# Who casts the gated tile: ScalarE and VectorE in place of VectorE and GpSimd, and a third relu buffer

### What does this kernel compute?

```python
state = alpha[:, :, t, :, None] * state + einsum('bhd,bhde', k[:, :, t], v[:, :, t])
y[:, :, t] = einsum('bhd,bhde->bhe', q[:, :, t], state)        # for t in range(S)

h = maximum(x @ w_in, 0)                                       # x: y, heads side by side
conv_out = sum(conv_w[k] * hp[:, k:k + S, :] for k in range(3))  # hp: h, padded by one row each side
x = (h * sigmoid(conv_out)) @ w_out

xn = (x - mean(x)) / sqrt(var(x) + 1e-6) * g_ln
out = x + maximum(xn @ w_ch1, 0) @ w_ch2
```

### What does the change do?

`h` gets a third buffer, indexed by the tile's number over all windows, and the relu's wait is for the gate product three tiles back. The cast of the gated tile to `g_hi` goes from VectorE to ScalarE, behind the sigmoid of the same tile; the subtraction that makes `g_lo` goes from GpSimd to VectorE. The staging tile `small` for the taps and gains (used once at the start) becomes a part of `k_row`.

```diff
+    NH = 3
-        small = sb("small", [NSM, P])
+        small = k_row[0:NSM, 0:P]
-        h = sb("h", [P, 2, HP_COLS])
+        h = sb("h", [P, NH, HP_COLS])
 # GpSimd
-                    elif what == "gate":
-                        pool.wait_ge(ghi_done, tiles1(g, n + 1))
-                        nc.gpsimd.tensor_tensor(g_lo[:, n % LAG, :], cv[:, n % LAG, :], g_hi[:, n % LAG, :].bitcast(F32),
-                                                ALU.subtract).then_inc(glo_done, 1)
 # ScalarE
                         act.wait_ge(h_done, tiles1(g, n + 1))
-                        act.wait_ge(g_done, tiles1(g, max(n - 1, 0)))
+                        act.wait_ge(g_done, max(tiles1(g, n + 1 - NH), 0))
...
-                        nc.scalar.activation(h[:, n % 2, 1:W + 2], ps_h[n % 2][:, w:w + W + 1], ACT.Relu).then_inc(h_copied, 1)
+                        nc.scalar.activation(h[:, tiles1(g, n) % NH, 1:W + 2], ps_h[n % 2][:, w:w + W + 1], ACT.Relu).then_inc(h_copied, 1)
...
                     elif what == "gate":
                         act.wait_ge(taps_done, 2 * tiles1(g, n) + 2)
                         nc.scalar.activation(cv[:, n % LAG, :], cv[:, n % LAG, :], ACT.Sigmoid).then_inc(gate_done, 1)
+                        act.wait_ge(g_done, tiles1(g, n + 1))
+                        if n >= LAG:
+                            act.wait_ge(acc1_done, tiles1(g, n - LAG + 1))
+                        nc.scalar.activation(g_hi[:, n % LAG, :], cv[:, n % LAG, :], ACT.Copy).then_inc(ghi_done, 1)
 # VectorE
                         dve.wait_ge(gate_done, tiles1(g, n + 1))
-                        nc.vector.tensor_tensor(cv[:, n % LAG, :], h[:, n % 2, 1 + w:1 + w + W], cv[:, n % LAG, :], ALU.mult).then_inc(g_done, 1)
-                        dve.wait_ge(g_done, tiles1(g, n + 1))
-                        if n >= LAG:
-                            dve.wait_ge(acc1_done, tiles1(g, n - LAG + 1))
-                        nc.vector.tensor_copy(g_hi[:, n % LAG, :], cv[:, n % LAG, :]).then_inc(ghi_done, 1)
+                        nc.vector.tensor_tensor(cv[:, n % LAG, :], h[:, tiles1(g, n) % NH, 1 + w:1 + w + W], cv[:, n % LAG, :], ALU.mult).then_inc(g_done, 1)
+                        dve.wait_ge(ghi_done, tiles1(g, n + 1))
+                        nc.vector.tensor_tensor(g_lo[:, n % LAG, :], cv[:, n % LAG, :], g_hi[:, n % LAG, :].bitcast(F32),
+                                                ALU.subtract).then_inc(glo_done, 1)
```

More of the change, by code:

```diff
@@ L465, in run @@
                         w = g % NW
-                        nc.scalar.activation(h[:, n % 2, 1:W + 2], ps_h[n % 2][:, w:w + W + 1], ACT.Relu).then_inc(h_copied, 1)
+                        nc.scalar.activation(h[:, tiles1(g, n) % NH, 1:W + 2], ps_h[n % 2][:, w:w + W + 1], ACT.Relu).then_inc(h_copied, 1)
                         act.wait_ge(h_copied, tiles1(g, n + 1))
                         act.wait_ge(glo_done, tiles1(g, max(n - LAG + 1, 0)))
-                        nc.scalar.activation(cv[:, n % LAG, :], h[:, n % 2, 1 + w:1 + w + W], ACT.Copy,
+                        nc.scalar.activation(cv[:, n % LAG, :], h[:, tiles1(g, n) % NH, 1 + w:1 + w + W], ACT.Copy,
                                              scale=taps[:, 1, n:n + 1]).then_inc(tap1_done, 1)
@@ L499, in run @@
                         act.dma_start(out[g // NW:g // NW + 1, o:o + P, :].rearrange("b s c -> s (b c)"), xrows[:, n, :]).then_inc(stored, 16)
-            act.dma_start(small[0:TAPS * FT1, :], conv_w.rearrange("k (t p) -> (k t) p", p=P)).then_inc(s_small, 16)
-            act.dma_start(small[TAPS * FT1:NSM, :], g_ln.rearrange("(t p) -> t p", p=P)).then_inc(s_small, 16)
+            act.dma_start(k_row[0:TAPS * FT1, 0:P], conv_w.rearrange("k (t p) -> (k t) p", p=P)).then_inc(s_small, 16)
+            act.dma_start(k_row[TAPS * FT1:NSM, 0:P], g_ln.rearrange("(t p) -> t p", p=P)).then_inc(s_small, 16)
             act.wait_ge(a_loaded[0], 16)
@@ L593, in run @@
                                 dve.wait_ge(taps_done, 2 * tiles1(g, n) + 1)
-                            nc.vector.scalar_tensor_tensor(out=cv[:, n % LAG, :], in0=h[:, n % 2, w + tap:w + tap + W],
+                            nc.vector.scalar_tensor_tensor(out=cv[:, n % LAG, :], in0=h[:, tiles1(g, n) % NH, w + tap:w + tap + W],
                                                            scalar=taps[:, tap, n:n + 1], in1=cv[:, n % LAG, :],
@@ L839, in turn_small @@
                 pe.wait_ge(s_small, 32)
-                pe.transpose(bank[6][:, 0:NSM], small[:, :], ident[0:NSM, 0:NSM]).then_inc(small_turned, 1)
+                pe.transpose(bank[6][:, 0:NSM], small, ident[0:NSM, 0:NSM]).then_inc(small_turned, 1)
             def run(g, plan):
```

### What did one profiled run look like?

One profiled execution on the slowest core, in us unless ns is written; L12 is line 12 of the kernel. 1 busy time (PEld: TensorE's weight loads), 2 busy tenths in 40 slices (PEclk: granted clock), 3 DMA queues, 4 the chain that ended last, 5 costly groups with the idle time before them and its releaser, 6 DMA issues.

```text
span 722.8 us, 12776 instructions
## 1 busy us (share of the span) xinstructions
PE 668.5 (92%) x5309; PEld 627.6 (87%) x5309; DVE 431.6 (60%) x815; ACT 238.3 (33%) x479; POOL 150.8 (21%) x172
## 2 busy tenths in 40 slices
PE   6775799999999989999899989999899999999897
PEld 5555679998899989999799989999799988999797
DVE  6976855576575665656465774746556664526432
ACT  3325542225422343215422344124422244114411
POOL 3445830103110130102210031102301032102200
PEclk9889799999999999999999999999999999999999
DMA  6746202230022301211022300223022200000000
GB/s 160 185 116 154 88 1 44 46 77 0 2 45 45 76 1 35 55 36 43 1 46 45 77 0 2 45 44 77 1 44 46 66 1 12 1 1 34 0 1 34
DMA packets 109379, 32.29 MB, mean 45 GB/s; under 512 B 100591, under 2 KB 108554, under 8 KB 109322
## 3 DMA queue, kind: packets, MB, share of 16 engines
q1 hardware_dynamic: 99840, 18.88, 13.2%
q10 hardware_dynamic: 9482, 12.60, 5.3%
HBM read 26.75 MB, written 4.72 MB: 44 GB/s over the span
## 4 chain that ended last, share of the span: by engine, by line
PE 74%; DVE 14%; ACT 5%; issue 3%; DMA 2%; ACTq 0%; DVEq 0%
PE bank L796 7%; PE bank L821 7%; PE bank L797 7%; PE bank L802 7%; PE bank L816 7%; PE bank L817 7%; DVE cv L594 5%; PE bank L769 4%; PE bank L774 3%; DVE cv L601 3%; PE bank L676 3%; PE bank L770 3%; PE bank L699 3%; PE bank L709 2%; ACT cv L470 2%
## 5 line engine op out<-in xcount | busy, mean ns | idle before, releaser
L621 DVE SCALAR_TENSOR_TENSOR g_lo<-bank,g_hi 128x384 fp32r<-128x384 f32 x96 | 52.7, 549 | 140.1 <-ACT g_hi L495 140.1
L594 DVE SCALAR_TENSOR_TENSOR cv<-h,small_t,cv 128x384 f32<-128x384 f32 x128 | 83.9, 660 | 63.3 <-ACT cv L470 56.6
L400 POOL TENSOR_TENSOR g_lo<-cv,g_hi 128x384 fp32r<-128x384 f32 x64 | 67.5, 1055 | 254.8 <-DVE g_hi L605 254.8
L495 ACT ACTIVATE g_hi<-bank 128x384 fp32r<-128x384 f32 x96 | 47.2, 492 | 216.6 <-PE bank L802 216.6
L796 PE MATMUL bank<-x_hi,w_ch_hi 128*128 128x384 f32 x288 | 102.1, 354 | 0.6 <-ACT x_hi L478 0.6
L816 PE MATMUL bank<-w_ch_hi,g_hi 128*128 128x384 f32 x288 | 97.8, 340 | 0.0
L797 PE MATMUL bank<-x_hi,w_ch_lo 128*128 128x384 f32 x288 | 97.4, 338 | 0.0
L817 PE MATMUL bank<-w_ch_lo,g_hi 128*128 128x384 f32 x288 | 96.7, 336 | 0.0
L769 PE MATMUL bank<-g_hi,w_out_hi 128*128 128x384 f32 x192 | 68.9, 359 | 29.8 <-DVE g_hi L605 29.8
L570 DVE RECIPROCAL k_hat<-decay 128x128 f32<-128x128 f32 x96 | 83.6, 917 | 2.1 <-PE bank L685 1.8
L395 POOL TENSOR_SCALAR_AFFINE_SELECT sc<-sc 128x512 f32<-128x512 f32 x48 | 29.3, 635 | 228.6 <-ACT sc L448 228.6
(11 more groups left out here) (84 smaller groups left out, 1163.6 us busy)
## 6 DMA issues: line engine op xcount, KB each, us to landing
a_in<-in_alpha_dram SPq DMA_DIRECT2D x24, 192.0 KB, 4.3
k_in<-in_k_dram SPq DMA_DIRECT2D x24, 192.0 KB, 2.7
q_in<-in_q_dram SPq DMA_DIRECT2D x24, 192.0 KB, 3.4
v_in<-in_v_dram SPq DMA_DIRECT2D x24, 192.0 KB, 3.5
scratch<-in_moe_w_ch_dram ACTq DMA_DIRECT2D x12, 384.0 KB, 3.4
out_dram<-scratch ACTq DMA_DIRECT2D x24, 192.0 KB, 3.5
scratch<-in_moe_w_in_dram ACTq DMA_DIRECT2D x6, 256.0 KB, 5.2
scratch<-in_moe_w_out_dram ACTq DMA_DIRECT2D x4, 384.0 KB, 3.4
```

The costliest lines, as they stand in the source:

```text
L400: nc.gpsimd.tensor_tensor(g_lo[:, n % LAG, :], cv[:, n % LAG, :], g_hi[:, n % LAG, :].bitcast(F32), ALU.subtract).then_inc(glo_done, 1)
L594: nc.vector.scalar_tensor_tensor(out=cv[:, n % LAG, :], in0=h[:, n % 2, w + tap:w + tap + W], scalar=taps[:, tap, n:n + 1], in1=cv[:, n % ...
```

### How long did it take before?

| | |
|---|---|
| median of 3 runs | 724.25 us (724.2 to 725.1) |
| the profiled execution | 724.52 us, span 722.8 us |
| busy | PE 668.5 us (92%), DVE 431.6 (60%), ACT 238.3 (33%), POOL 150.8 (21%) |
| chain that ended last | PE 74%, DVE 14%, ACT 5%, issue 3%, DMA 2% |
| matmuls idle for the gated high part (L769, all windows) | 29.8 us, released by the cast L605 |
| GpSimd's low part (L400) | 64 of 1055 ns, 67.5 us busy |
| ScalarE's relu (L466) waiting for the gate product (L601) | 76.0 us, 48 times |

### What was expected?

The prediction took the first MLP's loop through ScalarE and VectorE, about 3.6 us a tile against TensorE's 3.15, as the bound. Seven steady windows (21.5 us) plus the first (+1.5 us) gave +23 us: 747 us, range 739 to 752.

### Did it help?

New time over old: 1.0185, so slower.

The changed kernel takes 738.0 us (737.66 to 739.44) where the kernel before takes 724.67 in the same comparison: ratio 1.0185, 95% interval 1.0164 to 1.0205, or 13.3 us slower. The forecast was slower, at 747 us with a range of 739 to 752: right in direction, too large by 9 us.

A forecast was written before the change was run, and what follows sets the result against it.

The forecast's parts named there:

- The third buffer frees nothing: First MLP, ScalarE: the cast waits for the same gate product, so a third relu buffer gains nothing; no separate size.
- the relu's old wait: First MLP: the next relu waited for VectorE's gate product; claimed to return through the cast ahead of it; no separate size.
- VectorE's subtraction is off the loop: First MLP: VectorE's new subtraction runs while ScalarE does relu and centre tap, so it adds nothing to the loop.
- the price of the cast: First MLP, each steady window: six casts ahead of the last tile's relu, 0.51 us each, end the stage 3.1 us later.
- The tail: First MLP, behind the last tile's relu to the stage's end: claimed to stay about as long.
- 21.5 us: First MLP: total loss claimed for the seven steady windows, from about 3.1 us in each.
- The first window: First MLP where weight splitting slows VectorE: claimed to lose +1.5 us, since GpSimd's eight subtractions leave there.
- The prediction's other way: First MLP: VectorE speeds up without GpSimd, gated high-part waits of 29.8 us shrink a third: 714 us; chance of faster 0.04.

The follow-up runs named there:

- the low part alone: The kernel before with only the g_lo subtraction moved from GpSimd to VectorE, behind the cast that stays on VectorE, two relu buffers: 721.99 us, ratio 0.9961.

### Why was the prediction right in direction and too large?

**Main cause, shown.** The change makes the kernel 13.3 us slower because the cast moved to ScalarE waits there for VectorE's gate product, and the next tile's relu stands behind it in ScalarE's order. A tile of the first MLP takes 3.43 us in place of 3.09, and TensorE, which needs 3.15, pauses in every tile. With the cast alone moved, the tile also took 3.43 us and the kernel 744.5 us against 724.6. With the cast left on ScalarE but moved behind the next relu and centre tap, nothing else altered, the kernel took 715.6 us against the changed kernel's 738.0. So it is the order, not the work, that costs.

**The third buffer frees nothing: right.** The prediction said that the relu's old wait would come back through ScalarE's order. With two buffers again the changed kernel took 738.5 us, the same within the spread. The relu's 76.0 us of waiting became 88.6 us of the cast's waiting for the same instruction.

**VectorE's subtraction is off the loop: right.** Moved alone, it made the kernel 2.6 us faster (722.0 us): a tile still took 3.08 us.

**The step that failed: the price of the cast, "6 x 0.51 = 3.1 us" a window.** The prediction let each of the six casts ahead of the last tile's relu lengthen the loop by one whole ScalarE pass. A cast added only 0.34 us, and a steady window lost 1.9 us. The starts along the loop, in us:

| from start to start | before | after |
|---|---|---|
| cast to relu | - | 0.43 |
| relu to centre tap | 0.53 | 0.51 |
| centre tap to side taps | 0.65 | 0.65 |
| side taps to gate product | 1.27 | 1.26 |
| gate product to the pass that waited for it | 0.64 (relu) | 0.59 (cast) |
| sum | 3.09 | 3.44 |

The cast is 0.52 us long, but the relu behind it needs nothing of it and starts 0.43 us after the cast starts. The prediction took 0.50 to 0.53 us from the lengths and spacings of ScalarE's passes before. One spacing of 0.53 us, from relu to centre tap, is between passes of which the second reads what the first wrote, and there nothing overlaps. The other, from centre tap to the sigmoid of the tile before, belongs to a pass of 0.62 us: it already shows an overlap of 0.09 us between passes that do not depend on each other. The cast's overlap is as large, 0.52 - 0.43 = 0.09 us. The Trainium skill, in its page "ScalarE: Activation LUTs", section "What ACT_TABLE_LOAD costs", says that back-to-back activations overlap by about 93 ns; the trace agrees for passes that do not depend on each other.

The other 0.08 us come from three shorter steps in the table: the centre tap follows the relu 0.02 us sooner, the gate product comes 0.01 us sooner behind the taps, and the cast starts 0.05 us sooner after the product than the relu did. In the sixth window the time from the first relu to the last grew from 19.82 to 21.86 us, 2.04 us for six casts. The tail, from the last relu to the stage's end, which the prediction left as it was, shrank from 7.19 to 7.06 us. That leaves the 1.9 us. For seven windows the prediction had 21.5 us, and the stages lost 13.9.

**The first window, the smaller miss: +1.5 us forecast, +0.25 measured.** There GpSimd's weight splitting stretches VectorE's instructions. Before, two casts on VectorE took 1.85 and 1.88 us instead of 0.36, with the next tile's taps behind them. VectorE before, then GpSimd's weight splits, two to a row:

```profile
82.24 1.85 DVE L605 CAST g_hi<-cv 128x384 fp32r<-128x384 f32 x1
...
88.05 1.88 DVE L605 CAST g_hi<-cv 128x384 fp32r<-128x384 f32 x1
```

```profile
79.53 4.34 POOL L388 TENSOR_TENSOR w_ch_lo<-scratch,w_ch_hi 128x768 fp32r<-128x768 f32 x2 [0.57 <-ACT w_ch_hi L430]
...
85.44 4.26 POOL L388 TENSOR_TENSOR w_ch_lo<-scratch,w_ch_hi 128x768 fp32r<-128x768 f32 x2
```

On ScalarE the cast kept its 0.52 us in the same window (all 64 lie between 522 and 526 ns), while on VectorE the subtraction was stretched to 1.5 us twice. VectorE after:

```profile
76.39 1.52 DVE L604 TENSOR_TENSOR g_lo<-cv,g_hi 128x384 fp32r<-128x384 f32 x1 [0.59 <-ACT g_hi L475]
...
88.29 1.52 DVE L604 TENSOR_TENSOR g_lo<-cv,g_hi 128x384 fp32r<-128x384 f32 x1 [0.59 <-ACT g_hi L475]
```

From the first relu to the last, this window took 36.10 us in place of 35.75: the last tile, behind the splits, took 3.43 us in place of 3.09 as elsewhere, and among the tiles before it some gained what others lost. In the stage's length there, the cast alone cost 1.64 us and the low part alone gained 0.63, each read from one profile. How the small sum divides between the casts that left VectorE and the work that left GpSimd was not separated.

**The prediction's other way, 714 us because VectorE runs faster without GpSimd: not so.** Moving the subtraction off GpSimd is worth 2.6 us by itself, and 6.0 beside the moved cast (744.5 us with the cast alone moved, 738.5 with both moved, two buffers each), never enough to hide the cast.

### What carries over to other kernels?

Before an operation is moved to an idle engine, write down what it waits for and what stands behind it in that engine's order: a wait at the head holds everything behind it, and a buffer added for a later instruction is worth nothing if an earlier one still waits for the same event. Price an added pass in a loop by the distance from its start to the next start, with dependent and independent neighbours kept apart, not by its length. If the place in the order is the trouble, move the instruction behind work that is ready: here that turned a loss of 13 us into a gain of 9, with the third buffer now in use.

### What did the runs show of the hardware?

- An instruction of VectorE with two inputs in SBUF that begins well inside a subtraction of GpSimd ends a fixed time after GpSimd does, however long that lasts. The gate product takes 0.55 us alone. Begun 0.37 us after a subtraction of GpSimd it took 1.06 us and ended 0.42 us after it (530.09 + 1.06 against 529.72 + 1.01). Beside the longer weight splits, before, it took up to 2.19 us and ended 0.41 us after the split each time. VectorE's cast, with one input, ended 0.22 us after the split (82.24 + 1.85 against 79.53 + 4.34). The Trainium skill's page "SBUF — State Buffer", section "Who interferes with whom", says that an instruction of VectorE with two inputs in SBUF contends with one of GpSimd that reads SBUF; the trace agrees.
- After a wait for VectorE, ScalarE's cast starts 0.04 us after the product's end (509.85 after 509.26 + 0.55) and the relu 0.09 us after it (501.83 after 501.19 + 0.55, before). The cast reads SBUF and the relu PSUM; no run tells whether that is the reason.
